# Attention products as 64x64 and 128x64 blocks of the PE array, in a fused attention and two-MLP kernel

**Profile.** How to read it: one execution, slowest core, us unless ns; L and a number is a source line. 1 busy time by engine, 2 the same in 40 slices (tenths; PEclk the granted TensorE clock), 3 DMA queues, 4 the chain that set the end, 5 groups by cost and what they waited for, 6 DMA issues and landing times.

```text
span 826.8 us, 12717 instructions
## 1 busy us (share of the span) xinstructions
PE 810.4 (98%) x4976; PEld 728.0 (88%) x4976; DVE 404.0 (49%) x627; ACT 247.6 (30%) x465; POOL 187.7 (23%) x208
## 2 busy tenths in 40 slices
PE   7989999999999999999999999999999999999998
PEld 6878998999999998889888888888888888888887
DVE  7978778778778777642233222223222322322222
ACT  2452343433334333352232222212122222212212
POOL 7653554545436357420000000000000000000000
PEclk9999999999999999999999999999999999999999
DMA  9532252342433425141010101101010101001001
GB/s 283 172 114 79 85 155 88 101 146 78 139 107 110 161 92 161 49 134 43 16 38 1 40 3 36 38 1 39 0 38 0 38 0 38 0 0 39 1 1 39
DMA packets 27169, 55.81 MB, mean 67 GB/s; under 512 B 2560, under 2 KB 16000, under 8 KB 27136
## 3 DMA queue, kind: packets, MB, share of 16 engines
q1 hardware_dynamic: 27136, 55.35, 21.0%
HBM read 45.90 MB, written 9.44 MB: 67 GB/s over the span
## 4 chain that ended last, share of the span: by engine, by line
PE 92%; DVE 3%; issue 2%; POOL 2%; ACT 1%; DMA 0%; POOLq 0%; ACTq 0%; DVEq 0%
PE out_ps L926 6%; PE out_ps L924 6%; PE gate_ps L925 6%; PE gate_ps L926 6%; PE out_ps L925 6%; PE gate_ps L924 6%; PE val_ps L926 6%; PE val_ps L924 6%; PE val_ps L925 6%; PE y_ps L1009 4%; PE h_ps L924 4%; PE h_ps L926 4%; PE h_ps L925 4%; PE lnt_ps L931 3%; PE mlp_ps L924 2%; PE mlp_ps L926 2%
## 5 line engine op out<-in xcount | busy, mean ns | idle before, releaser
L882 DVE TENSOR_TENSOR prod<-gate,val_ps 128x512 f32<-128x512 f32 x71 | 48.8, 688 | 258.4 <-ACT gate L618 258.4
L618 ACT ACTIVATE gate<-gate_ps 128x512 f32<-128x512 f32 x71 | 42.5, 599 | 277.8 <-PE val_ps L926 277.8
L926 PE MATMUL out_ps<-wo_hi,prod_lo 128*128 128x384 f32 x288 | 97.1, 337 | 0.0
L924 PE MATMUL out_ps<-wo_hi,prod_hi 128*128 128x384 f32 x288 | 97.0, 337 | 0.0
L925 PE MATMUL out_ps<-wo_lo,prod_hi 128*128 128x384 f32 x288 | 96.7, 336 | 0.0
L926 PE MATMUL gate_ps<-y_hi,gv_lo 128*128 128x512 f32 (+1 forms) x219 | 86.0, 393 | 0.0
L925 PE MATMUL gate_ps<-y_lo,gv_hi 128*128 128x512 f32 (+1 forms) x219 | 85.8, 392 | 0.0
L924 PE MATMUL val_ps<-y_hi,gv_hi 128*128 128x512 f32 (+1 forms) x219 | 84.7, 387 | 0.0
L926 PE MATMUL val_ps<-y_hi,gv_lo 128*128 128x512 f32 (+1 forms) x219 | 84.6, 386 | 0.0
L924 PE MATMUL gate_ps<-y_hi,gv_hi 128*128 128x512 f32 (+1 forms) x219 | 84.6, 386 | 0.0
L925 PE MATMUL val_ps<-y_lo,gv_hi 128*128 128x512 f32 (+1 forms) x219 | 84.6, 386 | 0.0
(11 more groups left out here) (109 smaller groups left out, 1679.4 us busy)
## 6 DMA issues: line engine op xcount, KB each, us to landing
vrk_sb<-in_vrk SPq DMA_DIRECT2D x24, 576.0 KB, 6.0
rk_sb<-in_rk SPq DMA_DIRECT2D x24, 448.0 KB, 4.2
wq_sb<-in_w SPq DMA_DIRECT2D x24, 227.5 KB, 2.8
y_scratch<-yt_sb SPq DMA_DIRECT2D x36, 128.0 KB, 3.5
y_raw<-y_scratch SPq DMA_DIRECT2D x6, 768.0 KB, 4.3
gv_raw<-in_w_gate_val SPq DMA_DIRECT2D x20, 192.0 KB, 5.9
out<-out_sb SPq DMA_DIRECT2D x5, 768.0 KB, 3.5
wo_raw<-in_w_out SPq DMA_DIRECT2D x1, 2304.0 KB, 8.7
```

The lines of the kernel that those rows point to most:

```text
L618: nc.scalar.activation(gate[:, i, :], gate_ps[i][:, :], ACT.Sigmoid).then_inc(gate_ready, 1)
L882: nc.vector.tensor_tensor(prod[:, i, :], gate[:, i, :], val_ps[i][:, :], ALU.mult).then_inc(prod_ready, 1)
L924: nc.tensor.matmul(out_ap, hi, w_hi, start=first, stop=False)
L926: return nc.tensor.matmul(out_ap, lo, w_hi, start=False, stop=last)
```

**Timings so far.**

- time, median of 3 runs: 830.13 us (829.86 to 830.38)
- the profiled execution's own time: 828.56 us
- its span: 826.8 us, 12717 instructions
- PE busy: 810.4 us (98%), 4976 matmul records
- PEld busy: 728.0 us (88%)
- DVE busy: 404.0 us (49%)
- ACT busy: 247.6 us (30%)
- POOL busy: 187.7 us (23%)
- chain that ended last: PE 92%, DVE 3%, issue 2%, POOL 2%, ACT 1%
- mean granted TensorE clock: 0.996

**Computes.**

```python
def _attn_ref(r, k, v, w, u):            # B, H, S, D = 4, 8, 768, 48
    state = np.zeros((B, H, D, D), dtype=np.float32)
    for t in range(S):
        kt, vt, rt, wt = (k[:, :, t], v[:, :, t], r[:, :, t], w[:, :, t])
        cur = np.einsum('bhd,bhe->bhde', u[None] * kt, vt)
        y[:, :, t] = np.einsum('bhd,bhde->bhe', rt, state + cur)
        state = wt[:, :, :, None] * state + np.einsum('bhd,bhe->bhde', kt, vt)
    return y

def _moe_ref(x, w_in, w_out, g_ln):      # x 3072 x 384, w_in 384 x 1024
    h = x @ w_in
    e = np.exp(h - np.max(h, axis=-1, keepdims=True))
    solu = h * e / (np.sum(e, axis=-1, keepdims=True) + 1e-09)
    mu = np.mean(solu, axis=-1, keepdims=True)
    var = np.mean((solu - mu) ** 2, axis=-1, keepdims=True)
    return ((solu - mu) / np.sqrt(var + 1e-06) * g_ln) @ w_out

def _moe2_ref(x, w_gate, w_val, w_out):  # w_gate 384 x 1536
    gate = 1.0 / (1.0 + np.exp(-(x @ w_gate)))
    return gate * (x @ w_val) @ w_out
```

**Modification.** The masked scores of a head are a 128x128 matrix whose quarter (earlier outputs, later inputs) is all zero. The score products, the state product and the product with v are issued as 64x64 blocks of the array, and the increment as 128x64 blocks (48 of the columns used), and the zero quarter's product with v is left out. The two heads of a pair take opposite row halves: the score rows of odd heads are stored with halves swapped, and their v comes from a second copy of v with swapped halves, which is loaded in addition. y is accumulated in the banks of the scores, one bank for each head of a pair; its transposes go to a bank of their own, `xt_ps`. y falls into an early part, then comes the increment, then a late part (the second half's product with the other half of the scores). Key transposes stand before the scores. The state loses its off-diagonal blocks, so its update is one instruction, and its decay has half the columns.

```diff
--- before.py
+++ after.py
...
             scores_sb = tensor(ph, "scores_sb", [P, 2, PAIRS * C])
-            vrk_sb = tensor(ph, "vrk_sb", [P, 2, 3, DM])
+            vrk_sb = tensor(ph, "vrk_sb", [P, 2, 3 * DM + DM // 2])
             g_sb = tensor(ph, "g_sb", [P, PAIRS, C + 2])
             seed = tensor(ph, "seed", [P, PAIRS, C + 2])
-            state = tensor(ph, "state", [P, B, PAIRS, 2 * D])
+            state = tensor(ph, "state", [P, B, PAIRS, D])
             kt_sb = tensor(ph, "kt_sb", [P, PAIRS * ROWS])
             u_sb = tensor(ph, "u_sb", [P, DM])
-            before = tensor(ph, "before", [P, C], bf16)
+            before = tensor(ph, "before", [P, 2, C], bf16)
             factors = tensor(ph, "factors", [P, HEADS])
...
 
-            scores_ps = [psum(ph, f"scores_ps{h}", [P, PAIRS * C]) for h in range(2)]
+            scores_ps = psum(ph, "scores_ps", [P, 2, PAIRS * C])
             kt_ps = psum(ph, "kt_ps", [P, 512])
-            y_ps = psum(ph, "y_ps", [P, 512])
+            xt_ps = psum(ph, "xt_ps", [P, 512])
             h_ps = psum(ph, "h_ps", [P, FF1])
...
 
+        def plane(p, i):
+            return vrk_sb[:, p, i * DM:(i + 1) * DM]
+
+        def y_of_heads(h):
+            return scores_ps[:, h, 0:PAIRS * D]
+
         def lnt_place(b):
...
             def load_vrk(m, p):
-                sp.dma_start(vrk_sb[:, p, :, :], vrk[m, :, :, :]).then_inc(vrk_loaded[p], 16)
+                sp.dma_start(vrk_sb[:, p, :], vrk[m, :, :]).then_inc(vrk_loaded[p], 16)
 
...
                         sp.wait_ge(bonus_ready, m - 1)
+                        sp.wait_ge(y_done, m - 1)
                         load_vrk(m, p)
...
                 nc.gpsimd.tensor_tensor(y_sb[:, :].rearrange("p (h e) -> p h e", h=HEADS),
-                                        vrk_sb[:, 1 - p, 0, :].rearrange("p (h e) -> p h e", h=HEADS),
+                                        plane(1 - p, 0).rearrange("p (h e) -> p h e", h=HEADS),
                                         factors[:, :].unsqueeze(2).to_broadcast([P, HEADS, D]),
...
                         pool.wait_ge(r_ready_first, 1)
-                    rn, kn = (vrk_sb[:, p, i, :] for i in (1, 2))
+                    rn, kn = (plane(p, i) for i in (1, 2))
                     nc.gpsimd.tensor_tensor(rn, rn, kn, ALU.mult).then_inc(rk_ready, 1)
...
                 at_least(act, h_done, n)
-                nc.scalar.copy(x_hi[:, :, :].rearrange("p k t -> p (k t)"), y_ps[:, 0:DM]).then_inc(x_hi_ready, 1)
+                nc.scalar.copy(x_hi[:, :, :].rearrange("p k t -> p (k t)"), xt_ps[:, 0:DM]).then_inc(x_hi_ready, 1)
 
...
                 at_least(dve, bonus_ready, m)
-                nc.vector.tensor_tensor(y_sb[:, :], y_ps[:, 0:DM], y_sb[:, :], ALU.add).then_inc(y_kept, 1)
+                y = y_sb[:, :].rearrange("p (a h e) -> p h a e", a=PAIRS, h=2)
+                nc.vector.tensor_tensor(y, scores_ps[:, :, 0:PAIRS * D].rearrange("p h (a e) -> p h a e", a=PAIRS), y,
+                                        ALU.add).then_inc(y_kept, 1)
 
...
                 at_least(dve, delta_done, m)
-                for h in range(2):
-                    s = rows(state, h)[:, (b - 1) % B, :, h * D:(h + 1) * D]
-                    d = rows(kt_ps, h)[:, 0:DM].rearrange("p (a e) -> p a e", a=PAIRS)[:, :, h * D:(h + 1) * D]
-                    last = nc.vector.tensor_tensor(s, s, d, ALU.add)
-                last.then_inc(state_updated, 1)
+                s = state[0:ROWS, (b - 1) % B, :, :]
+                d = kt_ps[0:ROWS, 0:PAIRS * D].rearrange("p (a e) -> p a e", a=PAIRS)
+                nc.vector.tensor_tensor(s, s, d, ALU.add).then_inc(state_updated, 1)
 
...
                 at_least(dve, bonus_ready, m)
-                nc.vector.tensor_reduce(factors[:, :], vrk_sb[:, p, 1, :].rearrange("p (h e) -> p h e", h=HEADS),
+                nc.vector.tensor_reduce(factors[:, :], plane(p, 1).rearrange("p (h e) -> p h e", h=HEADS),
                                         AX.X, ALU.add).then_inc(factors_ready, 1)
...
                 at_least(dve, y_done, m - 1)
-                mask = before[:, :].unsqueeze(1).to_broadcast([P, PAIRS, C])
                 for h in range(2):
+                    mask = before[:, h, :].unsqueeze(1).to_broadcast([P, PAIRS, C])
                     last = nc.vector.tensor_tensor(
                         scores_sb[:, h, :].rearrange("p (a t) -> p a t", a=PAIRS),
-                        scores_ps[h][:, :].rearrange("p (a t) -> p a t", a=PAIRS), mask, ALU.mult)
+                        scores_ps[:, h, :].rearrange("p (a t) -> p a t", a=PAIRS), mask, ALU.mult)
                 last.then_inc(scores_kept, 1)
...
                 at_least(dve, x_hi_ready, m)
-                nc.vector.tensor_tensor(x_lo[:, :, :].rearrange("p k t -> p (k t)"), y_ps[:, 0:DM],
+                nc.vector.tensor_tensor(x_lo[:, :, :].rearrange("p k t -> p (k t)"), xt_ps[:, 0:DM],
                                         x_hi[:, :, :].bitcast(fp32).rearrange("p k t -> p (k t)"),
...
                 nc.vector.tensor_tensor(state[0:ROWS, b, :, :], state[0:ROWS, b, :, :],
-                                        g_sb[0:ROWS, :, 1:2].to_broadcast([ROWS, PAIRS, 2 * D]),
+                                        g_sb[0:ROWS, :, 1:2].to_broadcast([ROWS, PAIRS, D]),
                                         ALU.mult).then_inc(state_decayed, 1)
...
         def _(pe):
-            pe.wait_ge(ident_made, 4)
+            pe.wait_ge(ident_made, 6)
 
...
-            def transpose_ln(b, q):
+            def transpose_ln(b, q, y_of=None):
                 for j in range(KF1 // 2):
+                    if j == KF1 // 2 - 1 and y_of is not None:
+                        y_inputs(y_of, b)
                     k = q * (KF1 // 2) + j
...
                 at_least(pe, lnt_lo_ready, 2 * n - 3)
-                transpose_ln(b, 1)
-
-            def scores(n, b):
-                r, k = (rk_sb[:, b % 2, i, :, :] for i in range(2))
+                transpose_ln(b, 1, n if live(n, 0) else None)
+
+            def scores_inputs(n):
                 at_least(pe, kr_ready, n + 1)
...
                 at_least(pe, scores_kept, n)
+
+            def scores(n, b):
+                r, k = (rk_sb[:, b % 2, i, :, :] for i in range(2))
                 for a in range(PAIRS):
-                    for h in range(2):
-                        last = nc.tensor.matmul(scores_ps[h][:, a * C:(a + 1) * C], rows(k, h)[:, a, :],
-                                                rows(r, h)[:, a, :], start=True, stop=True)
+                    for half in range(2):
+                        for h in range(2):
+                            s0 = HR * ((half + h) % 2)
+                            last = nc.tensor.matmul(scores_ps[HR * half:HR * (half + 1), h, a * C:(a + 1) * C],
+                                                    rows(k, h)[:, a, s0:s0 + HR], rows(r, h)[:, a, :],
+                                                    start=True, stop=True, skip_group_check=True)
                 last.then_inc(scores_done, 1)
...
 
-            def y_product(n, b):
-                r = rk_sb[:, b % 2, 0, :, :]
-                v_p = vrk_sb[:, b % 2, 0, :]
+            def v_rows(b, h, half):
+                q = (half + h) % 2
+                return vrk_sb[HR * q:HR * (q + 1), b % 2, :], 3 * DM if h else 0, D if h else 2 * D
+
+            def y_inputs(n, b):
                 at_least(pe, scores_kept, n + 1)
...
                 at_least(pe, vrk_loaded[b % 2], loads_of(b, n, 16))
-                at_least(pe, x_lo_ready, n)
+
+            def y_product(n, b):
+                r = rk_sb[:, b % 2, 0, :, :]
                 for a in range(PAIRS):
+                    cols = slice(D * a, D * (a + 1))
                     if not state_starts(n):
-                        nc.tensor.matmul(y_ps[:, 2 * D * a:2 * D * (a + 1)], r[0:ROWS, a, :],
-                                         state[0:ROWS, b, a, :], start=True, stop=False, skip_group_check=True)
+                        for half in range(2):
+                            for h in range(2):
+                                t = slice(HR * half, HR * (half + 1))
+                                nc.tensor.matmul(scores_ps[t, h, cols], rows(r, h)[:, a, t], rows(state, h)[:, b, a, :],
+                                                 start=a == 0, stop=False, skip_group_check=True)
+                    for half in range(2):
+                        for h in range(2):
+                            t = slice(HR * half, HR * (half + 1))
+                            v, v0, step_v = v_rows(b, h, 0)
+                            s = slice(HR * h, HR * (h + 1))
+                            last = nc.tensor.matmul(scores_ps[t, h, cols], scores_sb[s, h, a * C + HR * half:a * C + HR * (half + 1)],
+                                             v[:, v0 + step_v * a:v0 + step_v * a + D], start=state_starts(n) and a == 0,
+                                             stop=half == 0, skip_group_check=True)
```

(55 more changed lines are left out.)

**Predicted.** The bound was VectorE's sum of y behind the reciprocal, not TensorE's busy time. 0.1 us a step (2.4 us) plus some 0.5 us in each of the last four (2 us): 830.1 - 4.4 = 825.7; predicted 826 us, range 815 to 846.

**After the run.** The kernel needs nearly the same time, 0.46% less.

| | before | after |
|---|---|---|
| median of 8 runs each | 829.52 us | 825.74 us (821.71 to 827.53) |
| ratio | | 0.9954, 95% interval 0.9939 to 0.9970 |
| profiled execution: its time, its span | 828.56, 826.8 us | 824.08, 822.3 us |
| PE busy | 810.4 us | 784.1 us |

The kernel is faster by 0.46%, 3.8 us. TensorE's busy time fell by 26.3 us, seven times as much. The times of the kernel after spread over 5.8 us, those of the kernel before over 2.1 us.

A forecast was written before the change was run, and what follows sets the result against it.

The forecast's parts named there:

- The bound: Transposes of y need VectorE's sum, just behind the reciprocal, so they come only about 0.1 us earlier, whatever TensorE saves.
- The gain of a step: Attention stage, 24 steps: 0.1 us saved a step, 2.4 us in all.
- The cost of a record: Early y, increment and late y, 96 records a step: about 20 ns each.
- The time within which they must end: Early y, increment and late y in a step: 96 records within some 2.5 us, 26 ns each.
- The strongest way to the other side: Column halves do not overlap: 96 records take 3.3 us, 0.7 us over the limit, 17 us in all; slower had chance 0.38.
- The scores: Score products, now behind 0.53 us of key transposes, must shrink by 0.2 us to hold the rest.
- The last four steps: Projection blocks stand before the transposes of y there: some 0.5 us saved in each, 2 us.
- VectorE's shorter state work: VectorE's smaller state operations in the attention stage fall into its waits; no size given.

**Why the prediction was right, and which terms were off.**

The forecast was 826 us, with TensorE saving much and the kernel little; 825.74 us came out. The mechanism was right, and the closeness of the total is in part luck, as the terms below show.

The main cause of the small gain is shown. y and the state's increment took 3.44 us of TensorE a step and now take 2.14 us, but the transposes of y that follow need VectorE's sum of y, and in each of the loop's steps the sum now waits for the reciprocal of the softmax sum, which no saving on TensorE moves. Of the 1.30 us saved, y's end came earlier by 0.47 us (3.01 to 2.54 us after the start of the maximum of h). 0.13 us (short steps) or 0.20 us (long steps) of that reached the sum, and the rest is slack ahead of the reciprocal, 0.26 us in the mean when seven transposes (0.77 us) were added ahead of y and 0.51 us of them arrived. The other 0.83 us is the increment: it ran behind y while VectorE formed the sum, so it cost little there, and ahead of y's late part it leaves TensorE idle instead. That is why TensorE idles 12.9 us in 14 steps of the loop, 0.92 us each: with the sum ahead of the reciprocal 0.66 us of it stayed. Whether the increment behind all of y, together with the sum ahead of the reciprocal, would bring that time back was not run.

- **The bound.** The prediction read from VectorE's timeline that the sum starts just behind a reciprocal which hangs on the maximum of h, so that the transposes can move only some 0.1 us. Right. With 0.77 us of transposes added behind y 14 steps of the loop took 204.63 us against 204.66; with the same 0.77 us ahead of y it took 211.76 us. With the state product left out of the old kernel, 1.05 us of TensorE a step, the kernel took 823.39 us, where 808 us would have come had TensorE's time counted in full.
- **The gain of a step** was put at 0.1 us and measured 0.20 us (2.80 us in 14 steps). Before, the sum started 0.21 us after the reciprocal's start in the one step and 0.28 us in the other (191.57 to 191.78, 204.97 to 205.25), because y ended last by that little; after, 0.08 us in both. These 0.13 and 0.20 us are 2.3 of the 2.80 us, and the old kernel without its state product, where nothing but this moved, gained 2.41 us in these steps. The prediction subtracted the reciprocal's printed end from the sum's start and took 0.12 us for all that could be had, but the sum started 0.08 us after the reciprocal's start, ahead of that printed end.
- **The cost of a record** was put at about 20 ns in one number. Early y, spread over four blocks, took 17 ns (1.08 us for 64), the increment 33 ns (0.52 for 16), late y 34 ns (0.54 for 16), 22 ns in the mean. y and increment together took 2.14 us instead of 3.44. The time within which they must end was put at 2.5 us; the run with 0.77 us added ahead of y gave 0.26 us of slack, so 2.4 us. The strongest way to the other side, with column halves that do not overlap, 34 ns for all records and 847 us, did not come: over four blocks a record took half of what it took over two row halves.
- **The scores** were to shrink by 0.2 us, or else the key transposes ahead of them would cost time. They did not shrink (1.10 us against 1.09); each block still moves all 128 columns, which may be why, but no run separates it. The long step got shorter by 0.26 us all the same: the mask starts 0.15 us later in it (11.24 against 11.09 us after the maximum), but the waits behind it on VectorE are gone, 0.29 us for ScalarE's copy of the LayerNorm transposes and 0.16 us for TensorE ahead of the maximum. What the new order of scores and key transposes costs alone was not run.
- **The last four steps** were put at 2 us, from projection blocks between y and its transposes, and measured 1.90 us beside the loop's 0.28 us in the step ahead of them, 2.18 us over the five. They were not alike: two gave 0.26 us and two 0.73 and 0.65 us.
- **Not foreseen: the start.** It took 0.5 us longer in the profiled execution, and 0.8 to 3.9 us in those of kernels built on it. The 0.5 us are no matter of the clock: the mean granted clock of the first 84 us was 0.96 in both executions. 0.67 us of it (10.32 to 10.99 us) came between the first two maxima, where TensorE now idles 0.95 us for VectorE's state update, ahead of the key transposes that the change put in front of the scores, and 0.78 us for the sum of y. In the late starts there are stretches with a granted clock of 0.50 (1.2 GHz), and one of them cost some 3 us. What brings them is open: TensorE was busy as little ahead of that stretch in the execution that kept 2.4 GHz. It is likely, but not shown, that they are why the times spread over 5.8 us, while the old kernel's spread over 2.1 us. With fillers of 1.1 us a step in the first four steps the median was 825.48 us; so the size of this loss is open.
- **Luck in the sum.** By stretches the forecast is 0.5 us for the first five steps, 1.4 us for the 14 and 2.5 us for the last five, 4.4 us in all. The profiles gave -0.5, 2.8 and 2.2 us, 4.5 us. The loop's gain was twice the forecast, and the start took the surplus back.
- VectorE's shorter state work gave nothing in the loop: with the update in two instructions again the 14 steps took 204.66 us, and the kernel before, with all its state work, still waited 0.26 us for the variance behind it.

**What to carry to other kernels.**

When TensorE is 98% busy, look in each step for the first product that needs another engine's answer, and follow that engine's own order back: here the answer came 0.13 or 0.20 us after the bound, and 1.30 us saved on TensorE (3.44 to 2.14 us) brought 0.2 us. Look also at what covers that answer: the increment behind y hid the sum, and a product that hides a wait cannot be moved or made shorter for its full price. Such a slack can be tested by adding the same work on either side of the suspected wait: free on one side, paid on the other. Small products in four blocks were cheap where both operands were short (17 ns a record at 48 moved columns); with 128 moved columns the scores gained nothing over two row halves (1.10 against 1.09 us).

**What the hardware showed.**

- fp32 records with 64 weight columns and 48 moved columns passed every 17 ns (15 ns in the middle, 0.12 us for 8) when they used all four 64x64 blocks in turn, and every 34 ns when only the row half changed. 128-row records with 48 weight columns that alternate between column halves took 33 ns with 48 moved columns, against 104 ns for 112 weight columns and 96 moved ones. The Trainium skill, page "TensorEngine Tiling (Array Packing)", section "Key Properties", says that different tiles can load weights and multiply in parallel; the trace agrees, 17 ns for four blocks against 34 ns for two.
- The same section says that a change of the tiling mode drains TensorE. In the kernel after, weight loads idle 0.17 us before the first state product of a step, where 64x64 blocks follow whole-array transposes; it may be this, and no run separates it.
- VectorE's decay of the state, 112x192, took 0.35 us or up to 0.77 us, by what GpSimd was doing. In the kernel after it started while GpSimd's L445 ran, took 0.59 to 0.77 us, and ended about 0.22 us behind that instruction, in each of the 14 steps between 100 and 300 us. With the update in two, or with the pad ahead of y, it started as L445 ended (to 0.03 us) or later, and took 0.35 us in every step. The old 112x384 form, which started behind GpSimd's instruction too, took 0.55 us. So the halved decay gained nothing in the kernel after, as far as these times show, because it now ran beside GpSimd. This shows where the extra time comes from, not by what means GpSimd holds VectorE up; the low part of x, which VectorE also forms beside L445, took its 0.55 us all the same. The two instructions in the timeline of the kernel after (with the update in two, L445 ended at 195.78 and the decay started at 195.79):

```profile
192.59 1.02 POOL L445 TENSOR_TENSOR gv_lo<-gv_raw,gv_hi  x1
...
193.14 0.69 DVE L775 TENSOR_TENSOR state<-state,g_sb 112x192 f32<-112x192 f32 x1
```
